# Block sums of v from the value tiles on TensorE in place of a second load of v

**Profiler page.** The page is one execution under the profiler, slowest core; times in us unless marked ns, Lnnn a source line. Parts: engine busy times, 40 slices in busy tenths (PEclk is TensorE's granted clock), DMA queues, the critical chain, the costliest instruction groups (busy, mean ns, idle before and its releaser), DMA issues.

```text
span 538.8 us, 9633 instructions
## 1 busy us (share of the span) xinstructions
PE 514.5 (95%) x3895; PEld 441.9 (82%) x3895; DVE 268.0 (50%) x438; ACT 233.0 (43%) x411; POOL 92.8 (17%) x129
## 2 busy tenths in 40 slices
PE   5887987799999999999999999999999999999997
PEld 5776867788998989999888888888888888888885
DVE  7765867858575866647662222243222234222222
ACT  5766646755666664545552222142222233222221
POOL 5547321212543022251010000000000000000000
PEclk9989999999999999999999999999999999999999
DMA  7899834797779858678400000130000012000002
GB/s 225 211 222 222 197 129 157 243 384 252 257 241 361 293 158 288 204 292 275 165 30 0 1 0 1 36 120 0 1 1 2 0 40 78 1 0 1 0 1 78
DMA packets 57826, 69.61 MB, mean 129 GB/s; under 512 B 22288, under 2 KB 40720, under 8 KB 57400
## 3 DMA queue, kind: packets, MB, share of 16 engines
q1 hardware_dynamic: 54328, 57.41, 34.5%
q0 software_dynamic: 3456, 11.60, 6.2%
HBM read 58.65 MB, written 10.06 MB: 128 GB/s over the span
## 4 chain that ended last, share of the span: by engine, by line
PE 84%; DMA 6%; DVE 3%; POOL 3%; SPq 1%; issue 1%; ACT 1%; POOLq 0%; DVEq 0%
PE psum L971 25%; PE psum L972 25%; PE psum L973 25%; DMA v_blk<-in_v 4%; POOL v_blk L593 2%; PE psum L812 1%; PE psum L965 1%; PE psum L750 1%; PE psum L1075 1%; DMA mean_rows<-v_mean 1%; DMA x_rows_sb<-x_rows,gather_tab 1%; PE psum L884 1%; DVE wa_lo L1713 1%; POOL v_blk L548 1%; PE psum L792 1%
## 5 line engine op out<-in xcount | busy, mean ns | idle before, releaser
L1821 DVE TENSOR_TENSOR h_sq<-h_relu 128x512 f32<-128x512 f32 x48 | 33.2, 692 | 140.2 <-ACT h_relu L1373 140.2
L1373 ACT ACTIVATE h_relu<-psum 128x512 f32<-128x512 f32 x48 | 28.7, 598 | 145.8 <-PE psum L973 145.8
L971 PE MATMUL psum<-wb_hi,h_hi 128*128 128x512 f32 x208 | 82.5, 397 | 0.1
L973 PE MATMUL psum<-wb_hi,h_lo 128*128 128x512 f32 x208 | 81.1, 390 | 0.0
L972 PE MATMUL psum<-wb_lo,h_hi 128*128 128x512 f32 x208 | 81.0, 389 | 0.0
L971 PE MATMUL psum<-x_hi,win_hi 128*128 128x512 f32 x192 | 74.9, 390 | 0.0
L973 PE MATMUL psum<-x_hi,win_lo 128*128 128x512 f32 x192 | 74.7, 389 | 0.0
L972 PE MATMUL psum<-x_lo,win_hi 128*128 128x512 f32 x192 | 74.7, 389 | 0.0
L971 PE MATMUL psum<-x_hi,wa_hi 128*128 128x256 f32 x224 | 63.8, 285 | 0.2 <-DVE x_lo L1724 0.2
L973 PE MATMUL psum<-x_hi,wa_lo 128*128 128x256 f32 x224 | 63.4, 283 | 0.0
L972 PE MATMUL psum<-x_lo,wa_hi 128*128 128x256 f32 x224 | 63.4, 283 | 0.0
(11 more groups left out here) (214 smaller groups left out, 868.4 us busy)
## 6 DMA issues: line engine op xcount, KB each, us to landing
w_raw<-in_moe_w SPq DMA_DIRECT2D x56, 512.0 KB, 5.9
win_raw<-in_moe_w_in POOLq DMA_DIRECT2D x8, 512.0 KB, 7.6
w_raw<-in_moe_w_out SPq DMA_DIRECT2D x8, 512.0 KB, 5.2
k_raw<-in_k SPq DMA_DIRECT2D x8, 384.0 KB, 4.2
q_raw<-in_q SPq DMA_DIRECT2D x8, 384.0 KB, 4.7
v_blk<-in_v SPq DMA_DIRECT2D x3, 1024.0 KB, 6.4
v_win<-in_v SPq DMA_DIRECT2D x8, 384.0 KB, 5.5
x_rows<-x_all SPq DMA_DIRECT2D x2, 1536.0 KB, 9.1
```

Of the source, the lines that this page charges most:

```text
L971: pe.matmul(o, l_hi, r_hi, start=start, stop=False)
L973: return pe.matmul(o, l_lo, r_hi, start=False, stop=stop)
L1373: act.activation(h_relu[f % 2][:, :], ps_h2[:, f % 2, :], ACT.Relu).then_inc(relu_made, 1)
L1821: dve.tensor_tensor(h_sq[f % 2][:, :], h_relu[f % 2][:, :], h_relu[f % 2][:, :], ALU.mult)\
```

**Starting point.**

- time, median of 3 runs: 541.18 us (539.62 to 544.9)
- the profiled execution's own time: 540.59 us
- its span: 538.8 us
- TensorE busy: 514.5 us, 95% of the span
- VectorE / ScalarE / GpSimd busy: 268.0 / 233.0 / 92.8 us
- chain that ended last: TensorE 84%, DMA 6%, VectorE 3%, GpSimd 3%

**Computes.**

```python
B, H, S, D = 2, 8, 768, 64;  block, window = 32, 16;  nb = S // block   # 24
k_sum = k.reshape(B, H, nb, block, D).max(axis=3)
v_sum = v.reshape(B, H, nb, block, D).mean(axis=3)
scores_l = where(|i - j| < window, scale * q @ k^T, -1e9)
scores_s = scale * q @ k_sum^T + log(block)
a = softmax(concat([scores_l, scores_s]))
attn = a @ concat([v, v_sum])
x = attn as 1536 rows of 512
x = moe(x)            # 8 experts, top 1: 512 -> 1024 -> 512
out = (relu(x @ w_in) ** 2) @ w_out      # 512 -> 2048 -> 512
```

**Patch.** The second load of v, its tile, its sums, their store to DRAM and their reload go. In their place TensorE adds up each block from the near values: for each query block i, one product of a 0/1 matrix `pick` (a window of it, 96 x 24) with `v_win[0:96, :, i, 0:64]`, accumulated over the 12 query blocks in rows 96 to 119 of PSUM. VectorE (ScalarE for the last pair) copies the sums to `v_win`, and GpSimd spreads them over the query blocks for all eight pairs (before, for six). The regroup copies of pairs 2 to 4 move from VectorE and ScalarE to GpSimd, which had those of pairs 5 to 7. SyncE issues its loads with fewer waits between, q and k of a pair ahead of the values of the pair before. Fourteen of TensorE's warming transposes ahead of the first pair go.

```diff
-            load_qk(0)
-            sp.dma_start(v_blk[:, 0, :], v_blocks[:, 0, :]).then_inc(vb_loaded[0], 16)
-            load_qk(1)
...
+            for pair in range(5, PAIRS):
+                load_qk(pair)
+                load_near((pair - 1) // 2, (pair - 1) % 2)
+            load_near(PAIRS // 2 - 1, 1)
...
+            after(pool.memset(pick[:, :], 0.0))
+            cols = pick[0:SUM0, NSUM - 2:NSUM]
+            after(pool.memset(cols, 1.0))
...
-            sum_chunk(1)
...
+            spread(0)
+            regroup(2)
+            regroup(3)
+            spread(1)
...
-            spread(2)
-            spread(3)
-            sum_chunk(2)
-            for pair in range(4, PAIRS - 1):
-                regroup(pair + 1)
-                spread(pair)
+            for pair in range(4, PAIRS):
+                regroup(pair)
+                spread(pair - 2)
+            spread(PAIRS - 2)
             spread(PAIRS - 1)
...
+            def sums(it, par):
+                pair = 2 * it + par
+                slot = v_slot(it, par)
+                pe.wait_ge(pick_made, 1)
+                pe.wait_ge(v_loaded[slot], 48 * (it // 2 + 1))
+                for i in range(SUBS):
+                    at = NSUM - 2 - 2 * i
+                    mm = pe.matmul(ps_sum, pick[0:SUM0, at:at + NSUM], v_win[slot][0:SUM0, :, i, 0:D],
+                                   start=(i == 0), stop=(i == SUBS - 1))
+                mm.then_inc(means_summed, 1)
...
             def turn_probs(it, par, g):
                 n = 2 * (2 * it + par) + g
+                if g == 0:
+                    pe.wait_ge(means_moved, 2 * it + par + 1)
...
+                    pe.wait_ge(means_spread, 2 * it + par + 1)
...
                 if pair > 0:
                     wait_turned(pair)
+                sums(*nxt)
                 turn_probs(it, par, 1)
...
-            keep_warm(psum[:, 4, :], 8)
+            sums(0, 0)
             fill(0, 1, 1)
-            keep_warm(psum[:, 4, :], 6)
+            keep_warm(psum[:, 4, :], 4)
             fill(0, 1, 2)
-            keep_warm(psum[:, 4, :], 4)
             pair_step(0, 0, True)
...
             wait_turned(5)
+            sums(3, 0)
             turn_probs(2, 1, 1)
...
             wait_turned(6)
+            sums(3, 1)
             turn_probs(3, 0, 1)
...
-                    if pair < 3:
-                        regroup_q(it + 1, par)
...
                 move_prob(it, par, 1)
+                move_sums(*nxt)
                 if fills:
                     key_max(it + 1, par)
-                if pair == 1:
-                    regroup_k(2, 0)
                 row_max(*nxt, 1)
```

More of the change, by code:

```diff
@@ L84, in build @@
         y_dram = nc.dram_tensor("y_rows", [N + HB * P, DM], F32).ap()
-        mean_dram = nc.dram_tensor("mean_rows", [B * H * NSUM, D], F32).ap()
         ident = sb("ident", [P, P])
@@ L111, in build @@
         wa_lo = sb("wa_lo", [P, PIECES * PIECE], F32R)
-        first = ExitStack()
-        v_blk = sb("v_blk", [P, 3, BLOCK * D], scope=first)
-        first.close()
         w_raw = sb("w_raw", [P, 2 * PIECES, PIECE])
@@ L137, in build @@
         x_all = sb("x_all", [P, B, TILES, DM], scope=one)
-        v_mean = sb("v_mean", [P, 3, D], scope=one)
+        pick = sb("pick", [P, 2 * NSUM - 2], scope=one)
+        sb("filler0", [P, 3 * D - (2 * NSUM - 2)], scope=one)
         emb_sb = sb("emb_sb", [E, DM], scope=one)
@@ L213, in build @@
         ps_qk = psum[:, 7, :]
+        ps_sum = psum[SUM0:COLS, 5, GT * P:GT * P + 2 * D].rearrange("p (h d) -> p h d", h=2)
         ps_emb = psum[:, 6, 0:KC * E]
@@ L252, in build @@
         band_made = sem("band_made")
-        half_summed = sem("half_summed")
         tau_loaded = sem("tau_loaded")
@@ L261, in build @@
         v_loaded = [sem(f"v_loaded{i}") for i in range(4)]
-        vb_loaded = [sem(f"vb_loaded{i}") for i in range(3)]
-        mean_made = sem("mean_made")
-        means_loaded = [sem(f"means_loaded{i}") for i in range(4)]
+        pick_made = sem("pick_made")
+        means_summed = sem("means_summed")
+        means_moved = sem("means_moved")
         means_spread = sem("means_spread")
-        means_stored = [sem(f"means_stored{i}") for i in range(3)]
         emb_loaded = sem("emb_loaded")
@@ L350, in build @@
         v_heads = v.rearrange("b h (i r) d -> r (b h i) d", r=QS)
-        v_blocks = v.rearrange("b h (n t) d -> (b h n) (t d)", t=BLOCK).rearrange("(c p) x -> p c x", p=P)
-        mean_heads = mean_dram.rearrange("(h n) d -> n h d", n=NSUM)
         w1_view = w1.rearrange("e (k p) (c f) -> e c p k f", p=P, c=PIECES)
@@ L412, in _ @@
             load_near(0, 0)
-            sp.dma_start(tau_sb[:, 0:1], tau.broadcast_to([P, 1])).then_inc(tau_loaded, 16)
-            sp.wait_ge(mean_made, 1)
-            load_means(0, 0)
             load_qk(2)
-            sp.dma_start(v_blk[:, 1, :], v_blocks[:, 1, :]).then_inc(vb_loaded[1], 16)
             sp.wait_ge(zeros_made, 2)
             load_near(0, 1)
-            load_means(0, 1)
-            sp.dma_start(mean_dram[0:P, :], v_mean[:, 0, :]).then_inc(means_stored[0], 16)
+            sp.dma_start(tau_sb[:, 0:1], tau.broadcast_to([P, 1])).then_inc(tau_loaded, 16)
             load_qk(3)
@@ L425, in _ @@
             load_qk(4)
-            sp.wait_ge(means_stored[0], 16)
-            sp.wait_ge(means_stored[1], 16)
-            load_means(1, 0)
             load_near(1, 1)
[L430 to L439, removed]
+            for pair in range(5, PAIRS):
+                load_qk(pair)
+                load_near((pair - 1) // 2, (pair - 1) % 2)
+            load_near(PAIRS // 2 - 1, 1)
             def store_x(b):
@@ L541, in _ @@
             pool.memset(mask[:, 1, GT, NEAR - PAD:NEAR], NEG).then_inc(consts_made, 1)
-            pool.wait_ge(vb_loaded[0], 16)
             pool.wait_ge(consts_made, 1)
[L545 to L554, removed]
+            after(pool.memset(pick[:, :], 0.0))
+            cols = pick[0:SUM0, NSUM - 2:NSUM]
+            after(pool.memset(cols, 1.0))
+            after(pool.affine_select(out=cols, in_=cols, compare_op=ALU.is_ge, fill=0.0, base=-PAD,
+                                     pattern=[[-BLOCK, 2]], channel_multiplier=1))
+            pool.affine_select(out=cols, in_=cols, compare_op=ALU.is_ge, fill=0.0, base=PAD + BLOCK - 1,
+                               pattern=[[BLOCK, 2]], channel_multiplier=-1).then_inc(pick_made, 1)
+            pool.wait_ge(pick_made, 1)
             for i in range(2, 4):
@@ L586, in split_win, with spread, regroup @@
                     .then_inc(win_split, 1)
[L589 to L597, removed]
-            sum_chunk(1)
+            def spread(pair):
+                at = pair % SLOTS
+                pool.wait_ge(means_moved, pair + 1)
+                pool.tensor_copy(v_win[at][SUM0:COLS, :, 1:SUBS, 0:D],
+                                 v_win[at][SUM0:COLS, :, 0:1, 0:D].broadcast_to([NSUM, 2, SUBS - 1, D]))\
+                    .then_inc(means_spread, 1)
+                pool.wait_ge(means_spread, pair + 1)
+                end_waits()
+            def regroup(pair):
+                for dst, src, loaded, done in ((k_side, k_raw, k_loaded, k_regrouped),
+                                               (q_side, q_raw, q_loaded, q_regrouped)):
+                    pool.wait_ge(qk_filled, 3 * pair - 3)
+                    end_waits()
+                    pool.wait_ge(loaded[pair % RAWS], 16 * (pair // RAWS + 1))
+                    pool.tensor_copy(dst[pair % 2][:, :, :, :].rearrange("p j h d -> p h j d"),
+                                     src[pair % RAWS][:, :, :, :]).then_inc(done[pair % 2], 1)
+                    pool.wait_ge(done[pair % 2], pair // 2 + 1)
+                    end_waits()
+            spread(0)
+            regroup(2)
+            regroup(3)
+            spread(1)
             pool.memset(ones[:, :], 1.0)
@@ L683, in scatter @@
                     scatter_rows(idx_s, b + 1)
-            pool.wait_ge(means_spread, PAIRS - 2)
+            pool.wait_ge(means_spread, PAIRS)
             end_waits()
@@ L801, in values @@
                     slot = v_slot(it, par)
-                    pe.wait_ge(v_loaded[slot], 48 * (it // 2 + 1) + 32 * (slot < 2))
-                    if it > 0:
-                        pe.wait_ge(means_spread, 2 * it + par - 1)
+                    pe.wait_ge(v_loaded[slot], 48 * (it // 2 + 1))
+                    pe.wait_ge(means_spread, 2 * it + par + 1)
                 if not (isinstance(n, int) and n == 0):
@@ L1190, in move_prob, with move_sums @@
                 act.copy(prob_t[:, hh, :], ps_prob[0:COLS, hh, 0:GT * P]).then_inc(prob_moved[hh], 1)
+            def move_sums(it, par):
+                pair = 2 * it + par
+                act.wait_ge(means_summed, pair + 1)
+                act.copy(v_win[v_slot(it, par)][SUM0:COLS, :, 0, 0:D], ps_sum).then_inc(means_moved, 1)
             def move_pair(pair, bank=4, half=0):
@@ L1268, in _ @@
```

(12 more changed lines are left out.)

**Predicted.** Until near 98 us the chain of waits ran through the second load of v up to 50 us, then almost wholly TensorE, which had little room. Added 21.3 us less 13.3 us gained: 8 us slower, 549 us (540 to 557).

**Effect.** The kernel now needs 2.0% more time.

The kernel after the change takes 552.25 us (550.98 to 552.55, 4 runs) against 540.4 us before (539.57 to 544.9, 4 runs): a ratio of 1.0197, 95% interval 1.0137 to 1.0257. It is slower by about 2%, clear of the noise. (The ratio is taken over the single runs; the quotient of the two medians is 1.022.) The profiled executions' spans are 550.5 and 538.8 us.

What follows compares the result with a forecast made beforehand.

Steps and rivals of the forecast that it cites:

- the length of the added products: On TensorE, per pair twelve float32 products of 128 columns one after the other: 2.9 us a pair, 23 us in all.
- The price of a product: On TensorE, 0.24 us a round, read from the second router product's eight rounds in 1.94 us; twelve rounds a pair.
- The strongest way to the other side: A product of the sums costs 0.12 us, its two records overlapping; added work about 11 us, time 538 us; no own chance.
- The waits: TensorE from 13.5 to 54 us: 7.2 us waits plus at most 2.4 us clock; some 8 of 9.6 us come back.
- the removed work: 3 MB of loads, GpSimd and VectorE sums, their store and reload, ScalarE and VectorE regroup copies, 14 warming transposes.
- an earlier start of 3 us: At pair 1: about 3 us gained, since the 8.38 us load no longer stands ahead of it.
- 2.3 us of warming transposes that go: On TensorE, 14 warming transposes removed at 0.165 us each, 2.3 us gained.
- 17.4: Ahead of the first router product: six sets of added products on TensorE cost 17.4 us.
- The seventh set: Ahead of the ranks: the seventh set of added products costs 2.9 us.
- The eighth set: Beside VectorE's routing: the eighth set of added products is mostly hidden, costing 1 us.

**Why the prediction was right.**

**The main cause is the length of the added products, as forecast.** The change puts on TensorE, for each of eight pairs, a set of twelve float32 products that takes 2.78 us, 22.3 us in all, on an engine that had 7 us of waits in the stretch from the first pair to the router product. With the same products in bfloat16 (0.85 us a set) and nothing else altered, the kernel took 538.14 us, 0.9896 of the kernel before, in place of 552.25 us, 1.0197 of it. With the products added to the kernel before, which keeps its second load of v, it took 553.48 us. So the products are enough to cause the loss, and without their length there is none.

**The price of a product was right.** It was read from the router product, whose 48 records in eight rounds took 1.94 us: 0.24 us for 128 columns. Measured: 2.78 us for twelve, 0.23 each. The Trainium skill's page "FP8 and Floating Point Precision" (section "TensorE Precision Notes") says that true float32 takes four passes through the array. The traces have 2.78 against 0.85 us for the set in float32 and in bfloat16, 3.3 times; no run here shows the passes themselves, or why it is less than four. The strongest way to the other side, a product at half the price because its two records overlap, did not come about; at a third of the price, in bfloat16, the kernel is indeed faster (538.14 us).

**The waits were taken up as forecast, but not for one reason.** About 8 of 9.6 us of TensorE's waits and low clock, counted from 13.5 to 54 us, were to come back. From the first probabilities (18.5 us before, 18.2 after) to the start of the router product, TensorE's idle time fell from 7.1 to 2.0 us, and its busy time without the five sets in that stretch (13.9 us) from 42.2 to 38.5 us, as the mean clock rose from 0.93 to 1.00. That is 8.8 us. The forecast set this against the removed work and did not ask whether longer steps alone would do it. They do: with the products added to the kernel before and its second load kept, the waits for regrouped keys vanished in that stretch as well, the token list came 1.7 us and the gather 0.2 us behind the kernel after. The rest of the change is worth more with short products: with one product per pair in place of twelve the gather came 5.4 us ahead of the kernel before, with bfloat16 products 3.6 us.

**Terms of the sum were mis-sized, and partly cancel; that the sum came near is in part luck.** Ahead of the first probabilities the forecast had one set, 2.9 us, against an earlier start of 3 us and 2.3 us of warming transposes that go: 2.4 us earlier. Measured: 0.3 us. The first keys of pair 1 are transposed 2.1 us earlier (10.91 against 12.99 us), so the start was worth 2.1 in place of 3 us. From there to the first probabilities the kernel takes 1.8 us longer (7.28 in place of 5.50 us) with a set of 2.78 us, so that the missing transposes gave about 1 us. In the traces of two other kernels with the same code up to there (without the eighth set, and with more warming transposes later) the first probabilities came at 18.84 and 18.93 us, so these figures are good to 0.7 us at best. From the first probabilities to the end of the router product, waits and clock then gave back more than forecast: 56.4 us in place of 52.7 with 13.9 us of sets, which is 10.2 us in place of 8. So at the end of the router product the kernel was 3.4 us late, where the forecast had 17.4 - 2.3 - 8 - 3 = 4.1 us.

The seventh set, put at 2.9 us ahead of the ranks, cost 2.8 us there (3.4 to 6.2 us late). The eighth set was put at 1 us, mostly hidden beside VectorE's routing. It measured 3.7 us from the ranks to the gather (6.2 to 9.9 us late). It stands in TensorE's list between the transposes of a pair and the product that lists the tokens, and VectorE was done 2.7 us ahead of that product (95.70 against 98.43 us), so nothing hid it; behind it GpSimd's spread, 1.41 us, runs ahead of the first gather and adds 1.0 us. Without the eighth set, its copy and its spread the gather came 3.1 us earlier and the kernel took 547.98 us.

**What was not in the sum:** while TensorE waited for the gathered rows its clock fell (0.64 and 0.50 from 106 to 112 us), so that eight transposes took 1.94 us in place of 1.06. With 34 warming transposes in those waits all four runs had a mean clock of 1.000 and the kernel took 551.06 us: a little over 1 us less. The Trainium skill's page "TensorE: Matmul & The Clock Gate" (section "HAM oscillation — how this bites in real kernels") tells that a wait for a transfer between two stretches of matmuls can bring the clock down. The trace agrees in that the clock fell around a wait of 2.41 us for the rows, with TensorE busy 1.52 and 1.37 of 3 us in the two stretches around the fall. How much waiting it takes is not shown: the kernel before, busy 1.47 of 3 us from 96 to 99 us, kept 1.00, so did the kernel before with the products added, busy 1.18 of 3 us from 106 to 109 us, and one of the four runs of the kernel after had a mean clock of 1.000.

**Left open:** how the gain of the rest (5.4 us at the gather with one product per pair) is shared between the removed load, the regrouping on GpSimd and the earlier loads; that wasn't tried.

The forecast of 549 us (540 to 557) thus stood 3 us low. In the profiled execution, 11.7 us later at the end where the forecast had 8, the eighth set with its spread is 2.7 us too much and the clock some 2 us (1 to 1.5 us by the times of the runs), while the way up to the ranks came out 0.8 us below the forecast.

**What to carry to other kernels.**

Work taken from the transfers and given, as arithmetic, to the engine that is nearly full has to be priced by the slack of that engine, not by the traffic that goes away: here 22.3 us of products met some 10 us of waits and low clock up to the router product. Price the product from a row of the same type and width; float32 against bfloat16 was 2.78 against 0.85 us for the same set, and that alone decided between 2% slower and 1% faster. Where an added set stands right behind the wait that gates it, as the eighth does, it is paid in full, copy and spread behind it included. Before crediting a removed load, ask whether the added work would have hidden it anyway.

**What the runs showed of the hardware.**

TensorE can read the upper halves of float32 words, every second bfloat16 element, as an operand: twelve products of 128 columns took 0.85 us, 0.07 us each. Whether the stride costs anything is not shown, since no run has the same products on packed bfloat16. The same kernel does not always have the same clock: over four runs of the kernel after the mean granted clock was 0.994 to 1.000, and the time 552.55 to 550.98 us.
